# Attention scores moved to the head of the round, and redundant full-array bf16 matmuls added

### What does this kernel compute?

```python
def _attn_ref(q, k, v):                  # 4 batches, 8 heads, 576 tokens, 64 wide
    q_d, k_d, v_d = (mean over groups of 4 tokens of q, k, v)      # 144 tokens
    out_up = np.repeat(sm_attn(q_d, k_d, v_d), 4, axis=2)          # pooled attention
    mask = np.abs(pos[:, None] - pos[None, :]) < 4
    scores = np.where(mask, scale * np.matmul(q, k.transpose(0, 1, 3, 2)), -1e9)
    out_local = np.matmul(softmax(scores), v)                      # local attention
    return out_up + out_local
# x = attention output, 2304 x 512
# then a soft mixture of 8 experts with 4 slots each (_moe_ref),
# then a dense mixture of 8 experts with Sinkhorn gating (_moe2_ref), both 512 -> 1024 -> 512
```

### Which lines change?

The scores of pair r are issued at the head of the round on TensorE, before the turn of pair r-2. VectorE takes the pooled maximum first, and ScalarE the pooled exponentials first. The mask matmul is issued three times in place of once, each with start=True, so that the last one counts. Before a pair's value products both banks that receive them are written by one bf16 matmul of 512 columns whose result the products then overwrite.

```diff
--- before.py
+++ after.py
@@ -38,7 +38,7 @@
 assert FT * D == UNIT and sum(n for _, n in CHUNKS) == TT
 
 NQK, NVW, NVR, NQP, NVP, NSM, NPT, WARM = 3, 4, 2, 2, 3, 3, 2, 2
-V_LAG, MIX_LAG = 2, 3
+V_LAG, MIX_LAG, MASKINGS = 2, 3, 3
 ROUNDS = PAIRS + MIX_LAG
 LOCAL, POOLED, MIXED, SHARED = 0, (1, 2), (3, 4), (5, 6, 7)
 UP_AT = 2 * SQ
@@ -581,10 +581,10 @@
                 turn_pooled(r - V_LAG)
             job((r, 0))
             if r < PAIRS:
-                exp_local(r)
+                exps_pooled(r)
             job((r, 1))
             if r < PAIRS:
-                exps_pooled(r)
+                exp_local(r)
             if r % 2 and loads < RING:
                 e.dma_start(slots[UNIT_SLOT[loads]], wts_d[loads, :, :]).then_inc(unit_in[UNIT_SLOT[loads]].sem, 16)
                 loads += 1
@@ -682,7 +682,6 @@
 
         def less_local(i):
             n, got = i % NSM, bank[LOCAL][:, 0:2 * NB * BK].rearrange("p (b k) -> p b k", k=BK)
-            on.wait_ge(stat_set, "set")
             on.wait_ge(scored, i)
             e.tensor_reduce(local_stat[:, n, 0, :], got, AX.X, ALU.max).then_inc(lmax.sem, 1)
             on.wait_ge(lmax, (i, "max"))
@@ -691,6 +690,7 @@
 
         def max_pooled(i):
             n = i % NSM
+            on.wait_ge(stat_set, "set")
             on.wait_ge(pscored, i)
             e.tensor_reduce(
                 pooled_stat[:, n, 0, :].rearrange("p (h m) -> p h m", h=2),
@@ -796,10 +796,11 @@
         for r in range(ROUNDS):
             if 0 <= r - MIX_LAG:
                 combine(r - MIX_LAG)
+            if r < PAIRS:
+                max_pooled(r)
             job((r, 0))
             if r < PAIRS:
                 less_local(r)
-                max_pooled(r)
             job((r, 1))
             if 0 <= r - 1 < PAIRS:
                 normalise(r - 1)
@@ -972,8 +973,10 @@
             on.wait_ge(mask_made, "mask")
             if i:
                 on.wait_ge(lmax, (i - 1, "less"))
-            e.matmul(bank[LOCAL][:, 0:2 * NB * BK], ident_b[:, :],
-                     mask_b[:, :].unsqueeze(1).broadcast_to([P, 2, NB * BK]), start=True, stop=False)
+            for n in range(MASKINGS):
+                e.matmul(bank[LOCAL][:, 0:2 * NB * BK], ident_b[:, :],
+                         mask_b[:, :].unsqueeze(1).broadcast_to([P, 2, NB * BK]), start=True,
+                         stop=(n < MASKINGS - 1))
             local_scores(at, 0).then_inc(scored_first.sem, 1)
             on.wait_ge(qk_pooled, i)
             if i:
@@ -1018,6 +1021,9 @@
             on.wait_ge(soft, (i, "turned"))
             if i:
                 on.wait_ge(x_made, (i - 1, 1))
+            for jb in range(2):
+                e.matmul(bank[MIXED[jb]][:, 0:BANK], ident_b[:, :],
+                         mask_b[:, 0:P].unsqueeze(1).broadcast_to([P, BANK // P, P]), start=True, stop=True)
             local_values(i, (0, 1)).then_inc(pv_first.sem, 1)
             on.wait_ge(v_pooled, i)
             on.wait_ge(pdT_copied, (i, 1))
@@ -1094,11 +1100,11 @@
         for r in range(ROUNDS):
             if r == V_LAG:
                 on.wait_ge(const_in, "gate")
+            if r < PAIRS:
+                scores(r)
             if 0 <= r - V_LAG < PAIRS:
                 turn_pooled(r - V_LAG)
             job((r, 0))
-            if r < PAIRS:
-                scores(r)
             job((r, 1))
             job((r, 2))
             if 0 <= r - V_LAG < PAIRS:
```

### What does the profiler show before the change?

One profiled execution on the slowest core, in us unless ns is written; L12 is line 12 of the kernel. 1 busy time (PEld: TensorE's weight loads), 2 busy tenths in 40 slices (PEclk: granted clock), 3 DMA queues, 4 the chain that ended last, 5 costly groups with the idle time before them and its releaser, 6 DMA issues.

```text
span 1181.7 us, 18556 instructions
## 1 busy us (share of the span) xinstructions
PE 1137.8 (96%) x8133; PEld 897.3 (76%) x8133; DVE 490.6 (42%) x842; ACT 332.6 (28%) x675; POOL 193.1 (16%) x127
## 2 busy tenths in 40 slices
PE   4999999887999999999999999999999999999998
PEld 3767676346788888888888888888888888888887
DVE  4555553427533533353335334433433353335331
ACT  2433332124222323232224223222322232223220
POOL 5332220104011202020202111011201120302000
PEclk9966555897999999999999999999999999999999
DMA  8676523683001100110101010101100110000111
GB/s 259 217 256 206 179 103 149 255 382 114 30 1 72 72 1 1 72 72 1 35 38 72 1 72 1 72 1 72 48 24 1 72 72 1 1 1 20 44 45 54
DMA packets 13952, 93.90 MB, mean 79 GB/s; under 512 B 1840, under 2 KB 2224, under 8 KB 9776
## 3 DMA queue, kind: packets, MB, share of 16 engines
q1 hardware_dynamic: 12864, 78.04, 18.4%
q10 hardware_dynamic: 1008, 14.68, 3.1%
HBM read 88.00 MB, written 4.72 MB: 78 GB/s over the span
## 4 chain that ended last, share of the span: by engine, by line
PE 93%; DVE 5%; ACT 1%; issue 1%; DMA 0%; SPq 0%; DVEq 0%; ACTq 0%
PE banks L1243 23%; PE banks L1245 22%; PE banks L1244 22%; PE banks L1219 6%; PE banks L1038 2%; PE banks L996 2%; PE banks L984 2%; PE banks L1054 1%; PE banks L1007 1%; PE banks L1148 1%; PE banks L1209 1%; PE banks L1210 1%; PE banks L1126 1%; PE banks L1084 1%; PE banks L1027 1%
## 5 line engine op out<-in xcount | busy, mean ns | idle before, releaser
L1243 PE MATMUL banks<-w_hi,h_hi 128*128 128x512 f32 x1152 | 455.3, 395 | 1.4 <-DVE acc L924 1.4
L1245 PE MATMUL banks<-w_hi,h_lo 128*128 128x512 f32 x1152 | 452.0, 392 | 0.0
L1244 PE MATMUL banks<-w_lo,h_hi 128*128 128x512 f32 x1152 | 449.4, 390 | 0.0
L908 DVE SCALAR_TENSOR_TENSOR h_lo<-banks,h_hi 128x512 fp32r<-128x512 f32 (+1 forms) x320 | 203.8, 638 | 486.8 <-ACT h_hi L652 486.8
L652 ACT ACTIVATE h_hi<-banks 128x512 fp32r<-128x512 f32 (+1 forms) x320 | 177.7, 555 | 590.4 <-PE banks L1219 590.4
L1245 PEld LDWEIGHTS banks<-w_hi,h_lo 128*128 128x128 f32 x1152 | 216.3, 188 | 51.8
L1243 PEld LDWEIGHTS banks<-w_hi,h_hi 128*128 128x128 f32 x1152 | 216.7, 188 | 48.1 <-DVE acc L924 1.9
L1244 PEld LDWEIGHTS banks<-w_lo,h_hi 128*128 128x128 f32 x1152 | 216.7, 188 | 47.7
L490 POOL TENSOR_TENSOR w_lo<-ring,w_hi 128x2048 fp32r<-128x2048 f32 x15 | 69.1, 4609 | 446.5 <-ACT w_hi L627 446.5
L1219 PE MATMUL banks<-cT,tst 128*128 128x512 f32 (+1 forms) x320 | 120.1, 377 | 1.3 <-DVE h_lo L908 1.3
L927 DVE SCALAR_TENSOR_TENSOR acc<-banks,prob,acc 128x512 f32<-128x512 f32 x126 | 93.5, 742 | 18.2 <-PE banks L1245 18.2
(11 more groups left out here) (137 smaller groups left out, 721.5 us busy)
## 6 DMA issues: line engine op xcount, KB each, us to landing
ring<-in_wts SPq DMA_DIRECT2D x25, 2048.0 KB, 8.4
ring<-in_wts ACTq DMA_DIRECT2D x7, 2048.0 KB, 10.2
qk<-in_qk SPq DMA_DIRECT2D x16, 587.0 KB, 5.1
vwin<-in_vwin SPq DMA_DIRECT2D x16, 384.0 KB, 6.2
vraw<-in_vpool SPq DMA_DIRECT2D x16, 288.0 KB
out<-acc SPq DMA_DIRECT2D x18, 256.0 KB, 2.0
mask<-in_mask SPq DMA_DIRECT2D x1, 96.0 KB, 3.5
ident<-in_ident SPq DMA_DIRECT2D x1, 64.0 KB, 3.2
```

The lines of the kernel that those rows point to most:

```text
L908: e.scalar_tensor_tensor(out=h_lo[:, g % 2, f, 0:w], in0=z_bank(g, f)[:, 0:w], scalar=0.0, in1=h_hi[:, g % 2, f, 0:w], op0=ALU.max, op1=AL ...
L1243: e.matmul(b[:, :], h_hi[:, g % 2, f, tile], w2_hi[:, f, :], start=(f == 0), stop=False)
L1244: e.matmul(b[:, :], h_hi[:, g % 2, f, tile], w2_lo[:, f, :], start=False, stop=False)
L1245: got = e.matmul(b[:, :], h_lo[:, g % 2, f, tile], w2_hi[:, f, :], start=False, stop=(f == FT - 1))
```

### What were the times without the change?

| | before |
|---|---|
| median of 3 runs | 1185.0 us |
| profiled execution | 1183.82 us, span 1181.7 us |
| TensorE busy | 1137.8 us, 96% of the span |
| VectorE, ScalarE, GpSimd busy | 490.6, 332.6, 193.1 us |
| chain that ended last | PE 93%, DVE 5%, ACT 1% |
| granted TensorE clock, 40 slices, in tenths | 9966555897999999999999999999999999999999 |

### What did the forecast say?

TensorE at half clock was taken to bound the attention rounds; 2.9 us less in each of 16 rounds, 47 us, would give 1138 us. About two thirds of that gain gave 1155 us, range 1135 to 1208.

### Faster or slower?

Slower: a run takes 0.58% more time than it did.

The changed kernel took 1192.7 us (median of 9 runs, 1186.6 to 1196.7) against 1184.2 us for the kernel before in the same comparison: ratio 1.0058, 95% interval 1.0041 to 1.0075. It is slower by 0.6%. The profiled execution took 1194.75 us (1183.82 us before).

What follows compares the result with a forecast made beforehand.

Steps and rivals of the forecast that it cites:

- TensorE sets the pace at half speed: Attention rounds: TensorE bounds them, 9.66 us each; 48 value-product records take 1.49 us, against 0.89 at the higher clock.
- The price of the additions and the length of a fast round: Attention rounds: two masks and two fills cost 0.9 us at full clock, 1.9 at half; a fast round takes 6.7.
- The share of the stage at the high clock: Attention: denser work keeps the clock up for most of the stage, giving about two thirds of a 47 us gain.
- The rival that a single gap spoiled it: Follow-up's rival, changed kernel: the 3.3 us gap at 60 us cut a lasting rise; at least 20 of 32 fast.
- Scores first give VectorE time: Before the turn, where TensorE waited 1.45 us once fast: scores first give VectorE time; other VectorE waits remain.
- strongest way to the other side: Attention: partly filled products leave the clock at half; additions cost 30 us in 16 rounds, 1215 us; slower 0.26.

### Why was the prediction wrong?

The forecast was 1155 us and faster; measured were 1192.7 us against 1184.2 us.

**The main cause.** The change adds two masks and two fills of the value banks a round, 64 matmuls that compute nothing new, and most were paid at the half clock, because four a round hardly raise it. The traces price them at 1.6 us a round at the half clock (0.64 for the masks, 0.99 for the fills), 25.6 us in 16 rounds. The trace shows 24.6 us more for masks and fills (17.3 and 15.4 us, where the masks before took 8.1). As the other work ran a little more often at the high clock, TensorE was busy for 18.1 us more (1155.9 us against 1137.8) and idle for 7.1 us less (36.8 against 43.9), which makes the 11.0 us between the two profiled spans. The additions alone, in the old order, made the kernel slower by 0.83% (interval 0.55 to 1.1%); the new order alone changed nothing that is clear of the noise (ratio 1.0004, interval 0.9986 to 1.0022). So the 0.58% that the change cost is the price of the additions.

**TensorE sets the pace at half speed: right.** The kernel before ran 48 records of value products in 1.49 us, and in 0.89 us in three stretches that came to 5 of 32 such groups; the prediction had seen one of the three. TensorE was busy nearly without a break in both kernels.

**The price of the additions and the length of a fast round: right.** The prediction put the additions at 0.9 us a round at full clock and 1.9 at half; 0.85 was measured at full (0.33 for the masks, 0.52 for the fills) and 1.6 at half. It put a fast round at 6.7 us; the changed kernel shows 6.60 us between two masks.

**The share of the stage at the high clock: this step failed.** The prediction said that the denser order would keep the clock up for most of the stage, for two thirds of the gain. A pair's local value products run in two half groups of 48 records, 32 in all; 5 ran at or near the fast duration before and 8 after (one execution each). The step rested on one stretch, from about 101 to 108 us, in which the clock had risen behind some transposes, a mask and scores. One rise shows that the clock can rise there, not that this pattern raises it. The same trace had the answer: the same run of work (three transposes, the turn, three transposes, the mask and the scores) came again at 144 us, and the value products behind it, at 150.9 us, took 1.49 us (timeline of the kernel before):

```profile
143.96 0.87 PE L1054 MATMUL banks<-ident,xT 128*96 128x128 f32 x3
144.63 1.17 PE L1007 MATMUL banks<-ident,pd 72*72 72x72 f32 x8
145.59 0.85 PE L1054 MATMUL banks<-ident,xT 128*96 128x128 f32 x3
146.23 0.53 PE L975 MATMUL banks<-mask_b,ident_b 128*128 128x384 bf16 x1
...
150.89 1.49 PE L1038 MATMUL banks<-plT,vwin 32*64 32x24 f32 x48
```

With the new order alone there was next to no rise (2 of 32), so the order that was counted on for it did not do it. With the additions, four a round, 8 to 12 of 32 were fast in three kernels, far from most.

**Could such matmuls raise the clock at all? Yes, with more of them.** With eleven added matmuls a round (five masks and six fills) 25 of 30 half groups ran at the fast duration, and the granted clock was 0.83 at 145 to 175 us (the higher level for about two thirds of that time), where the changed kernel has 0.51. The Trainium skill, in "TensorE: Matmul & The Clock Gate", Part 1, says that the throttled clock is the default and activity releases it. The runs agree: with none, four and eleven additions a round, 2 to 5 of 32, 8 to 12 of 32 and 25 of 30 half groups were fast. But in the kernel before TensorE counted as busy for all of 30 us in that window and stayed at 0.50, so the busy time of a profile row does not tell whether the clock will rise.

**Why the larger dose did not pay either.** With eleven added matmuls a fast round takes 7.82 us in place of 9.66 before, yet the kernel took 1193.4 us, ratio 1.0031 (interval 0.9994 to 1.0068). TensorE ran into gaps that no engine released, 16.3 us in seven; the kernel before has one, of 0.43 us. The faster pace is not their only condition: the new order alone, nearly all of it at the half clock, has five, of 4.6 us in all. With the seven weight loads moved behind the rounds the larger dose's gaps shrank to 3.3 us, all 31 half groups that stand whole were fast (the granted clock was 0.94 at 25 to 55 us, 0.98 at 145 to 175 us), and the attention, up to TensorE's first matmul on `sel_n`, ended at 188.5 us, where it had ended at 224.0 us, and at 214.6 us in the kernel before. So, as far as one profiled run of each shows, the gaps hang on the loads. The 26 us against the kernel before are not the clock's alone: the same move of the loads brought the changed kernel 10.4 us (226.1 to 215.7) with 12 of 32 fast, about as much as its runs differ among themselves, and the kernel before was not run with its loads moved. The gain did not reach the total, as the experts then waited for their weights (31.0 us in three waits), and the run took 1193.9 us. That the gaps are TensorE's supply of instructions, late behind the loads, fits all this: at the end of six of the seven gaps the trace has a packet of an instruction queue on its way or landed less than 0.4 us before, where such stretches fill 24% of the time from 20 to 224 us. But no row shows that TensorE waited for one.

**The rival that a single gap spoiled it: not so.** In the changed kernel a gap of 3.3 us ended the longest fast stretch. With the seven weight loads moved behind the rounds only one gap over 0.3 us is left, of 2.0 us and elsewhere, and still only 12 of 32 half groups were fast; the attention ended at 215.7 us, no better than the 214.6 us of the kernel before.

**Scores first give VectorE time: right, but worth little.** The prediction counted on VectorE having more time before the turn of the pooled probabilities. The turn's wait for them fell from 11.9 to 0.7 us, but 8.3 us of that was one wait in the start-up, where other waits grew; the waits in the later rounds, 0.93 to 1.45 us each, were only three. With the order alone TensorE was idle for 5.8 us less and busy for 6.5 us more, as it had 2 fast half groups in place of 5, and the total did not move.

The prediction named the true outcome as its strongest way to the other side, 1215 us, but put the additions at 30 us there, where 25.6 us is their measured price if all run at the half clock, and left out the 7.1 us less of idle time and what the clock gave where it was up. That the measured time still lies inside the stated range is luck, as the mechanism behind it had the kernel faster.

### What carries over to other kernels?

Filler that is meant to raise TensorE's clock has to be tried as a dose: four matmuls a round were paid at the half clock and lost 0.6%, eleven brought the clock up for most of the stage and still did not pay; no dose between or beyond was run. Judge the clock by the duration of one repeated group (0.89 or 1.49 us here) and count how often each appears; one fast stretch in a trace did not tell here how the next round would run. When a stage does get faster, look for what it now starves on before counting the gain: here gaps that shrank when the weight loads were moved took it back, and moving the loads made the next stage wait for them.

### What did the runs show that was not expected?

The granted clock of a profile can read 1.00 where TensorE runs at 1.2 GHz: in the run with the new order alone the window of 145 to 175 us reads 1.00, and every half group in it takes 1.49 us; the kernel before reads 1.00 at 25 to 55 us with the same durations. The rows of this case read so until the clock first changes in the trace. "TensorE: Matmul & The Clock Gate" of the Trainium skill warns in Part 1, under "Seeing it yourself", that the records of the clock's changes are not to be fully trusted one by one. Here it is the stretch ahead of the first change that misleads.

TensorE's gaps without a releaser, up to 3.84 us in mid group, came to 0.43 us in all before, 4.6 us with the new order alone, 3.1 us with the four additions alone, 4.3 us in the changed kernel and 16.3 us with eleven additions a round, and fell there to 3.3 us when 14 MB of loads were taken out of the stage. Each figure is from one execution.

The kernel with the order alone, which hardly ever saw the high clock in the attention, varied by 2.3 us in 10 runs (1184.5 to 1186.8); the kernel before varied by 10.1 us in 20 runs beside it (1179.7 to 1189.8). Of these 20 runs the eight whose mean granted clock reads 0.966 or more took 1187.9 us in the median, the other twelve 1184.2 us; as a profile reads 1.00 up to the first change, a high reading there goes with a late first rise. With eleven additions a round the ten runs spread over 27 us, from 1176.9 us (granted clock 0.972) to 1204.2 us (0.938). This suggests that rises of the clock that come by chance are a part of a kernel's spread; no run took it apart.
